# Attention into two mixture-of-experts layers: scatter wait moved, gating batches of 7, 8 and 9 tiles, one-hot rows on two engines

### What is the reference?

```python
def reference(q, k, v, mem_k, mem_v, moe, moe2):
    # B=4, 8 heads, S=768, head size 64; chunks of 32 queries, window 16 + 32 + 8 keys and 8 memory keys
    for each chunk: a = softmax(q_c @ [mem_k, k_window].T / 8);  out_c = a @ [mem_v, v_window]
    x = out as 3072 rows x 512
    # layer 1: 8 experts, two for each row
    noisy = x @ w_gate + log1p(exp(x @ w_noise)) * noise
    top2 = two largest of noisy;  w = softmax over the two
    x = sum over the two of w * (relu(x @ w1[e]) @ w2[e])          # 512 -> 1024 -> 512
    # layer 2: 8 experts, one for each row
    e = argmax(x @ w_gate2);  p = softmax(x @ w_gate2)[e]
    return p * (relu(x @ w1b[e]) @ w2b[e])
```

### What was edited?

It has four parts. The wait for a scatter's landing, and the release of the result buffer, move from behind a scatter to the head of the next one. The batches have 7, 8 and 9 tiles, and their steps are cut finer and placed at other tiles. VectorE makes the one-hot rows of the first choice and GpSimd those of the second. The tables that steer the weight splits are made behind the list of rows, and TensorE and ScalarE wait for `tabled` in place of `routed`. The first four weight pieces are loaded at tile 0 rather than 2 and the others at tiles 5 to 8; VectorE splits seven of the eight by tile 9. In layer 2 GpSimd gathers tile 4 ahead of the first scatter, as the wait's new place requires.

```diff
     def scatter(self, pool, t):
         s = self.s
+        if not (isinstance(t, int) and t == 0):
+
+            pool.wait_ge(s("scattered"), t * 16)
+            pool.sem_inc(s("y_free"), 1)
         pool.tensor_copy(self.to_row[:, :], self.row_of(pool, t)).then_inc(s("to_row"), 1)
...
         d.then_inc(s("scattered"), 16)
-
-        pool.wait_ge(s("scattered"), t * 16 + 16)
-        pool.sem_inc(s("y_free"), 1)
...
 second_experts, gpsimd:
-            for t in range(1, 4):
+            for t in range(1, 5):
                 pool.wait_ge(s("xt_done"), t)
                 x.gather(pool, t)
-            x.pool_loop(pool, 0, m)
+            x.scatter(pool, 0)
+            x.pool_loop(pool, 1, m)
...
-BT = 8
+AT, COUNT = (0, 7, 15), (7, 8, 9)
...
-    STARTS = [b * BT + BT + 1 for b in range(2)]
-    EXP = {t + 1: b for b, t in enumerate(STARTS)}
-    LN = {t + 2: b for b, t in enumerate(STARTS)}
-    PROB = {t + 3: b for b, t in enumerate(STARTS)}
-    RANK = {t + 3: b for b, t in enumerate(STARTS)}
-    PLACE = {t + 5: b for b, t in enumerate(STARTS)}
-    PIECE_IN = {6: 4, 8: 5, 10: 6, 12: 7}
-    PIECE = {4: 0, 5: 1, 6: 2, 7: 3, 8: 4, 15: 5, 16: 6, 23: 7}
+    EXP, LN, PROB = {9: 0, 17: 1}, {10: 0, 18: 1}, {14: 0, 20: 1}
+    RANK, PLACE = {13: 0, 20: 1}, {16: 0, 22: 1}
+    PIECE_IN = {5: 4, 6: 5, 7: 6, 8: 7}
+    PIECE = {3: 0, 4: 1, 5: 2, 6: 3, 7: 4, 8: 5, 9: 6, 23: 7}
...
 sync:
-                if t == 2:
+                if t == 0:
                     for j in range(NSTAGE):
                         load_piece(sp, sem, stage, w, 0, j)
...
 gpsimd:
+            def hots(b, lo, hi):
+
+                pool.wait_ge(sem("slots_ready"), b + 1)
+                if b > 0:
+                    pool.wait_ge(sem("place_done"), b)
+                bt.hot(pool, c, b, 1, lo, hi).then_inc(sem("hot_second"), 1)
...
+                if t == 13:
+                    hots(0, 0, 4)
+                if t == 14:
+                    hots(0, 4, COUNT[0])
...
+                if t == 20:
+                    hots(1, 0, 4)
+                if t == 21:
+                    hots(1, 4, COUNT[1])
...
+            hots(2, 0, 5)
+            hots(2, 5, COUNT[2])
             store_gates(2)
...
 vector, inside the loop over attention tiles (the first group stands before outputs(t), the second behind it):
+                if t in (10, 18):
+                    noise_ratio(t // 16)
+                if t in (11, 19):
+                    choose_one(t // 16, 0)
+                if t == 14:
+                    hots(0, 0, 3)
+                if t == 21:
+                    hots(1, 0, 4)
+                if t == 22:
+                    gate_weights(1)
                 outputs(t)
...
-                    if t == start + 2:
-                        noise_scale(b)
-                        choose_two(b)
-                    if t == start + 3:
-                        rank_slots(b)
-                        hots(b, 0)
-                    if t == start + 4:
-                        hots(b, 1)
-                        gate_weights(b)
+                if t in (10, 18):
+                    noise_scale(t // 16)
+                if t in (12, 19):
+                    choose_one(t // 16, 1)
+                    count_chosen(t // 16)
+                if t in (13, 20):
+                    rank_slots(t // 16)
+                if t == 14:
+                    hots(0, 3, COUNT[0])
+                if t == 15:
+                    gate_weights(0)
...
 vector, behind attention:
+            noise_ratio(2)
             noise_scale(2)
-            choose_two(2)
+            choose_one(2, 0)
+            x.low_x(dve, 1)
+            choose_one(2, 1)
+            count_chosen(2)
             x.turn(dve, 0)
-            x.low_x(dve, 1)
             rank_slots(2)
             x.turn(dve, 1)
             x.low_x(dve, 2)
-            hots(2, 0)
+            hots(2, 0, 5)
+            hots(2, 5, COUNT[2])
             x.low_h(dve, 0)
-            hots(2, 1)
+            place_table(dve, c, tt, step, total, bt, routes, tables)
             x.turn(dve, 2)
             gate_weights(2)
-            expert_tables(dve, c, tt, step, total, bt, routes, tables)
             x.low_h(dve, 1)
             add_places(2)
             rows(routes.row[:, :], PLACES).then_inc(sem("routed"), 1)
-            dve.wait_ge(sem("routed"), 1)
+            piece_tables(dve, tt, step, routes, tables, sem("tabled"))
```

More of the change, by code:

```diff
@@ L65, in constants @@
         "new_expert": sb("new_expert", [P, E, NT]),
-        "fresh": sb("fresh", [P, E, BT + 1], BF16),
+        **{f"fresh{b}": sb(f"fresh{b}", [P, E, COUNT[b] + 1], BF16) for b in range(3)},
         "slot_row": sb("slot_row", [P, 1]),
@@ L119, in make_constants @@
     step(pool.memset(c["new_expert"][:, :, 0:1], 0.0))
-    step(pool.memset(c["fresh"][:, :, :], 1.0))
-    step(pool.memset(c["fresh"][:, :, 0], 0.0))
+    for b in range(3):
+        step(pool.memset(c[f"fresh{b}"][:, :, :], 1.0))
+        step(pool.memset(c[f"fresh{b}"][:, :, 0], 0.0))
     step(pool.memset(c["ones_e"][:, :], 1.0))
@@ L420, in __init__ @@
         self.sel = scratch("noisy_sel", [P, 2, n, E])
-        self.any = scratch("noisy_any", [P, E, n + 1], BF16)
-        self.inc = scratch("noisy_inc", [P, E, n + 1], BF16)
+        self.any = [scratch(f"noisy_any{b}", [P, E, COUNT[b] + 1], BF16) for b in range(3)]
+        self.inc = [scratch(f"noisy_inc{b}", [P, E, COUNT[b] + 1], BF16) for b in range(3)]
         self.w = scratch("noisy_w", [P, 2, n])
@@ L440, in __init__, with ps_rank, hot @@
         self.empty = scratch("places_empty", [P, PLACES])
[L441 to L444, removed]
+        self.ps = ps[:, :, :].rearrange("p c n -> p (c n)")
+        self.ps_sum = self.ps[:, P:P + PLACES]
+        self.ps_total = self.ps[:, P - E:P]
+    def ps_rank(self, b):
+        return self.ps[:, 0:COUNT[b] * E]
+    def hot(self, eng, c, b, kk, lo, hi):
+        for t in range(lo, hi):
+            i, token = kk * max(COUNT) + t, AT[b] + t
+            slot = self.slot[:, kk, t:t + 1]
+            eng.tensor_scalar(self.hot_p[:, i, :], c["iota_b"][:, :], self.place[:, kk, t:t + 1], None, ALU.is_equal)
+            eng.tensor_scalar(self.hot_r[:, i, 0, :], c["iota_b"][:, 0:P], slot, c["token"][:, 0:1],
+                              ALU.is_equal, ALU.mult)
+            ins = eng.tensor_scalar(self.hot_r[:, i, 1, :], c["iota_b"][:, 0:P], slot, float(P * (token + 1)),
+                                    ALU.is_equal, ALU.mult)
+        return ins
 def front(nc, c, sem, att, bt, x, q, k, v, w_gates, x_d, x2_d, noise, w, tables):
@@ L515, in store_gates @@
                 pool.wait_ge(sem("gates_ready"), b + 1)
-                rows = x_d[(b * BT + 1) * P:((b + 1) * BT + 1) * P, DM:DM + E].rearrange("(t p) e -> p t e", p=P)
-                pool.dma_start(rows, bt.gates[:, b * BT:(b + 1) * BT, :]).then_inc(sem("gates_out"), 16)
+                lo, hi = AT[b], AT[b] + COUNT[b]
+                rows = x_d[(lo + 1) * P:(hi + 1) * P, DM:DM + E].rearrange("(t p) e -> p t e", p=P)
+                pool.dma_start(rows, bt.gates[:, lo:hi, :]).then_inc(sem("gates_out"), 16)
+            def hots(b, lo, hi):
[3 more added lines that the diff above has]
+                bt.hot(pool, c, b, 1, lo, hi).then_inc(sem("hot_second"), 1)
             for t in range(NT - 1):
                 store_x(t)
-                if t - 5 in STARTS:
-                    store_gates(STARTS.index(t - 5))
+                if t == 13:
+                    hots(0, 0, 4)
+                if t == 14:
+                    hots(0, 4, COUNT[0])
+                if t == 16:
+                    store_gates(0)
+                if t == 20:
+                    hots(1, 0, 4)
+                if t == 21:
+                    hots(1, 4, COUNT[1])
+            store_gates(1)
             for i in range(NB):
-                pool.wait_ge(sem(f"x_out{i}"), 16 * ((2 * BT - 1 - i) // NB + 1))
+                pool.wait_ge(sem(f"x_out{i}"), 16 * ((AT[2] - 1 - i) // NB + 1))
             pool.wait_ge(sem("gates_out"), 32)
@@ L623, in values, with ranks, places @@
                 mm.then_inc(sem("o_done"), 1)
-            def ranks(b):
+            def ranks(b, t):
                 pe.wait_ge(sem("any_ready"), b + 1)
[L628 to L631, removed]
-                  .then_inc(sem("rank_done"), 1)
[L634 to L643, removed]
+                pe.wait_ge(sem("xT_ready"), t)
+                n = COUNT[b]
+                pe.matmul(bt.ps_rank(b), c["before"][:, :], bt.any[b][:, :, 1:n + 1], start=True, stop=False)
+                pe.matmul(bt.ps_rank(b), c["ones"][:, :], bt.inc[b][:, :, 0:n], start=False, stop=True)
+                pe.matmul(bt.ps_total, c["ones"][:, :], bt.inc[b][:, :, n], start=True, stop=True)\
+                  .then_inc(sem("rank_done"), 1)
+            def places(b, t):
+                pe.wait_ge(sem("xT_ready"), t)
+                pe.wait_ge(sem("rank_read"), b + 1)
+                n = COUNT[b]
```

(150 more changed lines are left out.)

64 lines of the change are left out of this document (32 added, 32 removed).

### Where does the old version spend its time?

One profiled execution on the slowest core, in us unless ns is written; L12 is line 12 of the kernel. 1 busy time (PEld: TensorE's weight loads), 2 busy tenths in 40 slices (PEclk: granted clock), 3 DMA queues, 4 the chain that ended last, 5 costly groups with the idle time before them and its releaser, 6 DMA issues. The chain is left out here.

```text
span 1317.2 us, 29877 instructions
## 1 busy us (share of the span) xinstructions
PE 1148.7 (87%) x7963; PEld 924.9 (70%) x7964; DVE 665.3 (51%) x1406; ACT 286.0 (22%) x712; POOL 318.2 (24%) x440
## 2 busy tenths in 40 slices
PE   5777767799999999999999899984669999999995
PEld 4666655687777877778777687763457888887773
DVE  2666757555244353443454524422728535566860
ACT  3554420111111211112111111112501112212121
POOL 2001021233232332322333233320012222222321
PEclk8778678899999999999999999997869999999998
DMA  9886853566566565674665746445338745678851
GB/s 335 290 287 209 289 205 94 179 185 205 144 179 188 139 204 152 178 205 128 184 183 176 205 116 190 110 113 129 81 120 271 229 148 183 207 249 243 282 190 53
DMA packets 122355, 245.55 MB, mean 186 GB/s; under 512 B 14350, under 2 KB 67726, under 8 KB 122304
## 3 DMA queue, kind: packets, MB, share of 16 engines
q1 hardware_dynamic: 45504, 112.05, 25.7%
q10 hardware_dynamic: 58272, 83.96, 19.9%
q0 software_dynamic: 18528, 48.83, 15.9%
HBM read 169.19 MB, written 76.39 MB: 186 GB/s over the span
## 5 line engine op out<-in xcount | busy, mean ns | idle before, releaser
L1465 PE MATMUL moe_ps_y<-weights,moe_h_hi 128*128 (+1 forms) x640 | 271.2, 424 | 32.4 <-DVE moe_h_lo L1575 19.5
L1465 PE MATMUL moe_ps_h<-weights,moe_x_hi 128*128 (+1 forms) x640 | 257.6, 403 | 19.5 <-DVE moe_x_lo L1556 19.5
L1575 DVE SCALAR_TENSOR_TENSOR moe_h_lo<-moe_h_moved,moe_h_hi 128x256 fp32r<-128x256 f32 x320 | 114.5, 420 | 307.3 <-ACT moe_h_hi L1539 307.3
L1466 PE MATMUL moe_ps_y<-weights,moe_h_hi 128*128 (+1 forms) x640 | 264.4, 413 | 0.0
L1467 PE MATMUL moe_ps_y<-weights,moe_h_lo 128*128 (+1 forms) x640 | 263.3, 411 | 0.0
L1466 PE MATMUL moe_ps_h<-weights,moe_x_hi 128*128 (+1 forms) x640 | 255.1, 399 | 0.0
L1467 PE MATMUL moe_ps_h<-weights,moe_x_lo 128*128 (+1 forms) x640 | 254.6, 398 | 0.0
L1539 ACT ACTIVATE moe_h_hi<-moe_h_moved 128x1024 fp32r<-128x1024 f32 x80 | 84.7, 1059 | 435.9 <-PE moe_ps_y L1467 389.7
L1465 PEld LDWEIGHTS moe_ps_y<-weights,moe_h_hi 128*128 128x128 f32 x640 | 128.1, 200 | 65.2 <-issue 30.4
L142 DVE TENSOR_TENSOR weights<-stage,weights (+1 forms) x128 | 156.9, 1226 | 20.7 <-DVE weights L140 20.1
L1465 PEld LDWEIGHTS moe_ps_h<-weights,moe_x_hi 128*128 128x128 f32 x640 | 122.1, 191 | 53.0 <-issue 20.6
(11 more groups left out here) (232 smaller groups left out, 930.2 us busy)
## 6 DMA issues: line engine op xcount, KB each, us to landing
stage<-in_w SPq DMA_DIRECT2D x128, 512.0 KB
h_d<-moe_h_turned ACTq DMA_DIRECT2D x80, 512.0 KB
moe_h_moved<-h_d ACTq DMA_DIRECT2D x320, 128.0 KB, 3.1
k_sb<-in_k SPq DMA_DIRECT2D x24, 512.0 KB, 6.6
v_sb<-in_v SPq DMA_DIRECT2D x24, 512.0 KB, 4.2
x_d<-zero SPq DMA_DIRECT2D x26, 256.0 KB, 3.7
q_sb<-in_q SPq DMA_DIRECT2D x24, 256.0 KB, 5.3
x_d<-x_sb POOLq DMA_DIRECT2D x24, 256.0 KB, 5.9
```

Source lines behind the costliest of these rows:

```text
L1465: pe.matmul(out, a_hi, b_hi, start=(i == 0), stop=False)
L1466: pe.matmul(out, a_hi, b_lo, start=False, stop=False)
L1575: last = dve.scalar_tensor_tensor(out=self.h_lo[:, :, cols], in0=self.h_moved[:, a, :, :], scalar=0.0, in1=self.h_hi[:, :, cols].bitcast(F ...
```

### How long did it take before?

| | |
|---|---|
| median of three runs | 1309.25 us |
| profiled execution, own time | 1318.89 us |
| its span in the trace | 1317.2 us |
| TensorE matmul busy | 1148.7 us, 87% |
| VectorE busy | 665.3 us, 51% |
| GpSimd busy | 318.2 us, 24% |
| ScalarE busy | 286.0 us, 22% |
| DMA, all queues | 245.55 MB, mean 186 GB/s |

### What was predicted before the run?

The prediction took TensorE to be the limit in the two loops over expert tiles, where most of the time passes. Its terms summed as 14 + 7 - 2 + 1 = 20 us, giving 1289 us, range 1276 to 1303.

### What happened to the run time?

New time over old: 0.9671, so faster.

The changed kernel takes 1263.45 us (median of four, 1263.32 to 1267.11) against 1308.28 us for the kernel before, run beside it (median of four, 1301.94 to 1310.9). The ratio is 0.9671 with a 95% interval of 0.9632 to 0.9710: 3.3% faster, some 44 us.

The account below looks back on a forecast made before the run.

Parts of the forecast that it names:

- The loop's term: Expert loops: gathers start some 3 us earlier, with the scatter's landing wait moved behind the gather; gain 12 to 16 us.
- Attention: Attention stage: finer gating steps on VectorE give back about half of TensorE's waits for xT copies, 7 us.
- the weight loads: Attention stage: weight loads that now come first, where DMA is busiest, may cost 1 to 3 us.
- Handover: Between attention and the expert loops: little expected, net gain 1 us.
- The step on the turned tile: Between the stages: turning the first hidden tile moves behind the second choice; the second first product waits about 3.7 us.
- the row table: Between the stages: half the one-hot rows and the later tables leave VectorE some 7 us earlier; table ready at 225.1 before.
- The way to the other side: GpSimd one-hot instructions over 1 us, or blocking VectorE, hold the row table some 20 us; end near 1316; slower: 0.05.

### Why was the prediction wrong?

The main cause of the measured outcome: with the wait for a scatter's landing behind the scatter, gathers came late in 14 passes of the first expert loop, those in which VectorE splits three or four pieces of weights, and each cost about 4 us. With the wait at the next scatter none is late. That move alone takes the kernel from 1316.3 to 1256.1 us (ratio 0.9544), more than the full change (0.9671); everything else in the change, without it, makes the kernel slower (1.0091).

- **The loop's term was mis-sized: forecast 12 to 16 us, measured 56.8.** The mechanism was right: the forecast had gathers start some 3 us earlier. The gather's start, counted from the transposes that free its buffer, came down from 6.4 us (7.9 with weight splits beside it) to 3.5, and the 16.6 us of waits for rows went. But I took that direct wait for the whole price. A late gather brought 1.2 us of waiting for rows, 0.8 us more in front of the next product, and then some 3.3 us at a granted clock of 0.50, which cost another 1.6. The second part stood in the table of waits as 11.8 us without a named releaser, and I had put it aside. All of it stood in the rhythm: 13.0 and then 14.4 us between tiles that otherwise come every 11.6. When gathers were made some 3 us later again, with the wait in its new place, the loop took 36.1 us more in one run, for 11.7 us of direct waits. Of the 36.1 us, 4.8 were another wait that the edit itself brought, for weight splits.

- **Attention: forecast 7 us less 2 for the weight loads; not shown.** The waits for xT did fall, from 13.9 to 2.4 us, but TensorE then stood 7.2 us for GpSimd's one-hot rows. In the profiled execution the first expert tile starts at 175.2 us in place of 181.7. Yet the kernels with the same attention stage start it anywhere from 175.2 to 182.1 us over five traces, and those with the old one at 179.5 and 181.7. A gain of 5 us can't be told from that spread. What the earlier weight loads cost was not measured by itself.

- **Handover: forecast a gain of 1 us; it lost 8.9** (59.5 us from the first expert tile to the fourth, in place of 50.6). The step on the turned tile was right in kind and small in size: forecast 3.7 us, while the third tile came 13.9 us after the second in place of 7.9, 6.0 more. With the turn put back ahead, the handover took 54.5 us. The step that failed in direction is the row table, which was to be ready earlier since half the one-hot rows and the later tables would leave VectorE some 7 us earlier. VectorE was done with what stood ahead of the table at 217.8 us in place of 224.0, which is no gain counted from the first expert tile (42.7 us in place of 42.4), and the row table needs GpSimd's half too. That took 0.71 to 0.79 us for an instruction that takes VectorE 0.25 to 0.31, and so 24 us for 27 of them; TensorE stood 7.0 us for it, and the table came at 227.8 us, 2.7 later than before, and 9.2 later counted from the first expert tile. With those rows back on VectorE the handover took 55.2 us.

- **The way to the other side** was named rightly, one-hot work on GpSimd, and happened in part. With those rows back on VectorE the handover was 4.3 us shorter, and not 20: an instruction took 0.8 us and not over 1 (two of the 27 did, 1.50 and 1.74), and TensorE had products left for most of that time.

- **Layer 2** gained nothing from the moved wait (311.5 us from first to last tile before, 312.9 after; 310.2 with the moved wait alone). It had no late gathers beyond its first tile.

The errors have opposite signs. In the two traces the loop gave some 43 us more than forecast and the handover 10 us less; by the medians the result is 26 us below the forecast.

### What carries over to other kernels?

Price a wait of the limiting engine by what it does to the distance between iterations, not by its own length: take the intervals between the same instruction of successive passes and subtract the undisturbed one. Put the wait for a transfer's landing where its buffer is next needed, above all on an engine that also issues loads for the next iterations. Before giving half of a job to a second engine, time one instruction of that form there: the half that ends last sets the time, and here it was the slower engine's.

### What did the runs show of the hardware?

With a gap of 1.2 us and one of 0.9 us close behind it, TensorE's granted clock fell to 0.50 for some 3.3 us. A matmul of the expert products took 0.63 us there in place of 0.40, and they started 0.43 us apart in place of 0.23. Before the change this followed all 14 late gathers; with the gathers made late again it followed five of 13, so which gaps it takes isn't settled.

The same bf16 comparison against a scalar, 128 x 192, took 0.77 us on GpSimd and 0.26 on VectorE; the two 128 x 128 forms, a comparison and a multiplication, took 0.79 and 0.71 against 0.31 and 0.25 (medians of 24 each, after the change). The Trainium skill ("GPSIMD Engine Reference", Engine selection) puts GpSimd at roughly half of VectorE's speed for two inputs and near line rate for one. Here, with one tensor input of 16-bit data, it took 2.6 to 2.9 times as long, and the measurement decides. How much of that is a fixed part of such small instructions isn't shown. Beside VectorE's low part of a hidden tile, which reads two inputs from SBUF, one of these took 1.74 us.
